# Attention, routing and two MLPs on one core: one group of mixes per step, score tiles 3 and 0 next to each other

## The edit

TensorE's step is put in another order. All four parts of a pair's mix stand together, two steps after its scores. Score tile 3 is the last thing of a step and tile 0 the first of the next; tiles 1 and 2 stand together. The transposes of tiles 1 to 3 move into the following step, and the q of pair n+2 is transposed in step n instead of that of pair n+1. ScalarE's and VectorE's steps are put in matching orders, steps -1 to 3 and the last ones get orders of their own, and GpSimd does `over_rms` and `squares` ahead of `x_squares` and two of the four weight sums in each step. Waits are added where an order no longer implies them.

```diff
             for n in range(-2, PAIRS):
-                load_v(0, n + 1)
+                load_v(0, n)
@@ GpSimd
                         first_weight_sums(nc, c, pool, 4 * step + 1)
+                    else:
                         last_weight_sums(nc, c, pool, 4 * step + 2)
             def step(it, n):
-                x_squares(it, n - 3)
                 if n != -2:
                     over_rms(it, n + 2)
                     squares(it, n + 3)
+                x_squares(it, n - 3)
                 weight_quarters(it, n)
@@ VectorE, the step of the loop (the branches for steps -1, 1, 2, 3 and 24 are left out)
-                row_max(it, n, 0)
-                row_max(it, n, 1)
-                low(it, n + 1, 0, QL, QH, q_lo, q_hi)
-                b_copy(it, n - 1, 3)
-                if n > -1:
-                    sums(it, n + 2, 0)
-                    sums(it, n + 2, 1)
-                low(it, n + 1, 1, KL, KH, k_lo, k_hi)
-                row_max(it, n, 2)
-                x_rows_out(it, n - 2)
-                row_max(it, n, 3)
-                logits(it, n - 2)
-                b_copy(it, n, 1)
+                sums(it, n + 2, 0)
+                row_max(it, n, 0)
+                sums(it, n + 2, 1)
...
+                    low(it, n + 1, 0, QL, QH, q_lo, q_hi)
+                    b_copy(it, n - 1, 1)
+                    low(it, n + 1, 1, KL, KH, k_lo, k_hi)
+                    row_max(it, n, 1)
+                    row_max(it, n, 2)
+                    logits(it, n - 2)
+                    b_copy(it, n - 1, 3)
+                    x_rows_out(it, n - 2)
                 over_den(it, n - 1)
                 pair_squares(it, n - 3)
+                row_max(it, n, 3)
@@ ScalarE, the step of the loop
+                    exp_head(it, n, 0, 0)
+                    a_copy(it, n - 1, 1)
+                    exp_head(it, n, 0, 1)
...
+                        high(it, n + 1, 1, KH, k_hi, k_turned)
+                    a_copy(it, n - 1, 2)
+                    out_T(it, n - 2)
+                    b_copy(it, n - 1, 2)
+                    a_copy(it, n - 1, 3)
+                    exp(it, n, 1)
...
+                    exp(it, n, 2)
+                    b_copy(it, n, 0)
...
+                        high(it, n + 2, 0, QH, q_hi, q_turned)
                 exp(it, n, 3)
+                if at != PAIRS - 1:
+                    a_copy(it, n, 0)
@@ TensorE; turn_a and turn_b are the two halves of turn_probs
-                scores(it, n, 0)
...
-                scores(it, n, 1)
...
-                turn_probs(it, n - 1, 2)
-                turn(it, n + 1, 0)
-                turn_probs(it, n - 1, 3)
-                mix(it, n - 2, 2)
-                mix(it, n - 2, 3)
...
-                    turn(it, n + 1, 1)
-                turn_probs(it, n, 0)
-                scores(it, n, 2)
-                scores(it, n, 3)
...
-                turn_rows(it, n - 2)
-                route(it, n - 2)
-                turn_probs(it, n, 1)
-                mix(it, n - 1, 0)
-                mix(it, n - 1, 1)
+                if at == 1:
+                    scores(it, n, 0)
+                    keep_busy(tqk, 7)
+                    scores(it, n, 1)
+                    turn_probs(it, n - 1, 2)
+                    turn(it, n + 1, 0)
+                    turn_probs(it, n - 1, 3)
+                    scores(it, n, 2)
+                    turn_a(it, n, 0)
+                    turn(it, n + 1, 1)
+                    turn_b(it, n, 0)
+                    scores(it, n, 3)
+                    return
+                scores(it, n, 0)
+                for i in range(NT):
+                    mix(it, n - 2, i)
+                turn_probs(it, n - 1, 1)
+                turn(it, n + 1, 0 if at in (2, 3) else 1)
+                turn_probs(it, n - 1, 2)
+                scores(it, n, 1)
+                scores(it, n, 2)
+                turn_a(it, n - 1, 3)
+                if at in (2, 3):
+                    turn(it, n + 1, 1)
+                    turn_b(it, n - 1, 3)
+                    turn_a(it, n, 0)
+                    route(it, n - 2)
+                else:
+                    route(it, n - 2)
+                    turn_b(it, n - 1, 3)
+                    turn_a(it, n, 0)
                 turn_rows(it, n - 2)
-                route(it, n - 2)
-                turn_probs(it, n, 1)
-                mix(it, n - 1, 0)
-                mix(it, n - 1, 1)
+                if at != 2:
+                    turn(it, n + 2, 0)
+                turn_b(it, n, 0)
+                scores(it, n, 3)
@@ TensorE, behind step 23
+            turn_probs(0, last, 1)
+            mix(0, last - 1, 0)
+            mix(0, last - 1, 1)
             turn_probs(0, last, 2)
```

More of the change, by code:

```diff
@@ L405, in weight_corners @@
                     load_corners(sp, 1, w_l2, c.raw0, c.raw0_in)
-                elif n >= 0 and n % 2 == 0:
+                elif n >= 0 and n % 2 == 1:
                     sp.wait_ge(c.w_sum, 4 * step)
@@ L530, in _ @@
             over_rms_of(nc.gpsimd, 0, 1).then_inc(first_normed[1], 1)
-            pipeline(step, -2, PAIRS, pool, {-2: emb_norm, 1: lambda: constants(nc, c, r, pool), 21: logits_early,
+            pipeline(step, -2, PAIRS, pool, {-2: emb_norm, 3: lambda: constants(nc, c, r, pool), 21: logits_early,
                                             22: shift_early})
@@ L602, in logits @@
                     dve.wait_ge(routed, p + 1)
+                    dve.wait_ge(den_step, 2 * p + 2)
                     over = rden[:, s, :, :].unsqueeze(3).to_broadcast([P, 2, NT, E])
@@ L622, in over_den @@
                         dve.wait_ge(routed_out, p - 1)
+                        dve.wait_ge(x_ready, p - 1)
                     nc.vector.tensor_scalar(rden[:, s, :, :], den[:, s, :, :], 1e-9, None, ALU.add).then_inc(den_step, 1)
@@ L651, in step @@
                     return
-                row_max(it, n, 0)
-                row_max(it, n, 1)
-                low(it, n + 1, 0, QL, QH, q_lo, q_hi)
-                b_copy(it, n - 1, 3)
-                if n > -1:
+                at = n if isinstance(it, int) else None
+                if at == -1:
+                    low(it, 0, 0, QL, QH, q_lo, q_hi)
+                    low(it, 0, 1, KL, KH, k_lo, k_hi)
+                    return
+                if at == 1:
+                    row_max(it, n, 0)
+                    row_max(it, n, 1)
@@ new lines, in step @@
+                    row_max(it, n, 3)
+                    over_den(it, n - 1)
+                    return
+                sums(it, n + 2, 0)
+                row_max(it, n, 0)
+                sums(it, n + 2, 1)
+                if at in (2, 3):
+                    b_copy(it, n - 1, 1)
+                    low(it, n + 1, 0, QL, QH, q_lo, q_hi)
+                    row_max(it, n, 1)
+                    row_max(it, n, 2)
+                    b_copy(it, n - 1, 3)
+                    low(it, n + 1, 1, KL, KH, k_lo, k_hi)
+                    logits(it, n - 2)
+                    x_rows_out(it, n - 2)
+                elif at == PAIRS:
+                    b_copy(it, n - 1, 3)
+                    x_rows_out(it, n - 2)
+                    logits(it, n - 2)
+                else:
+                    low(it, n + 1, 0, QL, QH, q_lo, q_hi)
+                    b_copy(it, n - 1, 1)
+                    low(it, n + 1, 1, KL, KH, k_lo, k_hi)
+                    row_max(it, n, 1)
+                    row_max(it, n, 2)
+                    logits(it, n - 2)
+                    b_copy(it, n - 1, 3)
+                    x_rows_out(it, n - 2)
@@ L665, in step @@
                 over_den(it, n - 1)
                 pair_squares(it, n - 3)
+                row_max(it, n, 3)
+                if at == PAIRS - 1:
+                    b_copy(it, n, 1)
             def emb_scale():
@@ L846, in _, with exp_head @@
         def _(act):
-            def exp(it, n, j):
+            def exp_head(it, n, j, h):
                 if there(it, n):
@@ L853, in exp @@
                         act.wait_ge(den_step, 2 * p - 2)
[L854 to L857, removed]
+                    nc.scalar.activation(PR[:, h, j, :], sc[j % 2][0:P, h, 0:S], ACT.Exp,
+                                         bias=negmax[:, s, j, h:h + 1],
+                                         accum_out=den[:, s, h, j:j + 1]).then_inc(exped, 1)
+            def exp(it, n, j):
+                for h in range(2):
+                    exp_head(it, n, j, h)
             def a_copy(it, n, j):
@@ L873, in high @@
                 if there(it, n):
-                    act.wait_ge(turned, 2 * it + n + 1)
+                    p = 2 * it + n
+                    act.wait_ge(turned, p + 1)
+                    if there(it, n - 2):
+                        act.wait_ge(scored, 4 * p - 4)
                     nc.scalar.activation(HI[:, n % 2, :], turn_bank(it, n, i)[:, 0:S], ACT.Copy, scale=gains[:, i:i + 1]).then_inc(done, 1)
@@ L883, in out_T @@
                         act.wait_ge(routed, p)
```

(98 more changed lines are left out.)

## What the kernel has to compute

```python
def rmsnorm(x, g):
    rms = np.sqrt(np.mean(x * x, axis=-1, keepdims=True) + 1e-06)
    return x / rms * g
q_n, k_n = (rmsnorm(q, g_q), rmsnorm(k, g_k))
scores = 1.0 / np.sqrt(64) * np.matmul(q_n, k_n.transpose(0, 1, 3, 2))
attn = np.exp(scores - np.max(scores, axis=-1, keepdims=True))
attn = attn / (np.sum(attn, axis=-1, keepdims=True) + 1e-09)
x = np.matmul(attn, v)              # heads side by side: rows of 768
# then, for each of 1792 rows:
#   expert = argmax(x / |x| @ (emb / |emb|).T / tau), gate = its softmax weight
#   y = gate * relu(x @ w1[expert]) @ w2[expert]
#   out = sigmoid(y @ w_gate) * (y @ w_val) @ w_out
```

## Baseline

| | us |
|---|---|
| measured, median of 3 (lowest to highest) | 1116.33 (1115.69 to 1116.85) |
| the profiled execution | 1115.16, span 1113.7 |
| TensorE busy in the stretch 56 to 280 | all of it, clock 1.00 |
| VectorE busy in 140 to 168 (28 us) | 23.70 |
| ScalarE busy in 140 to 168 | 22.05 |
| GpSimd busy in 140 to 168 | 24.67 |
| TensorE busy in 0 to 28, in 28 to 56, in 280 to 308 | 24.18, 27.30, 25.15 |

### One profiled run, no edit

How to read it: one execution, slowest core, us unless ns; L and a number is a source line. 1 busy time by engine, 2 the same in 40 slices (tenths; PEclk the granted TensorE clock), 3 DMA queues, 4 the chain that set the end, 5 groups by cost and what they waited for, 6 DMA issues and landing times. The chain is left out here.

```text
span 1113.7 us, 22135 instructions
## 1 busy us (share of the span) xinstructions
PE 1093.4 (98%) x7402; PEld 974.3 (87%) x7403; DVE 767.3 (69%) x1409; ACT 609.0 (55%) x1445; POOL 360.6 (32%) x361
## 2 busy tenths in 40 slices
PE   8999999999989999999999899999999999999997
PEld 7666666666689999999999899999999999999997
DVE  7788888887785655565557875575579674674762
ACT  6878878788765655565556752341344442441440
POOL 6987888878420111011105103010012002000002
PEclk9999999999999999999999999999999999999999
DMA  4465645544247876787577341331331334331312
GB/s 129 121 175 173 197 144 145 167 145 124 71 125 209 216 194 172 206 214 198 166 199 195 93 141 45 114 106 51 107 107 44 114 107 149 108 107 49 111 41 99
DMA packets 207780, 149.66 MB, mean 134 GB/s; under 512 B 12446, under 2 KB 203550, under 8 KB 207718
## 3 DMA queue, kind: packets, MB, share of 16 engines
q1 hardware_dynamic: 203910, 133.80, 42.7%
q0 software_dynamic: 3568, 14.82, 4.4%
q10 hardware_dynamic: 240, 0.23, 0.1%
HBM read 128.29 MB, written 20.53 MB: 134 GB/s over the span
## 5 line engine op out<-in xcount | busy, mean ns | idle before, releaser
L2175 PE MATMUL qb<-BH,l_WH 128*128 128x448 f32 x504 | 184.7, 366 | 0.6 <-DVE quads L1981 0.6
L2176 PE MATMUL qb<-BL,l_WH 128*128 128x448 f32 x504 | 184.1, 365 | 0.0
L2177 PE MATMUL qb<-BH,l_WL 128*128 128x448 f32 x504 | 184.0, 365 | 0.0
L1877 ACT ACTIVATE l_WH<-stream 128x384 fp32r<-128x384 f32 x209 | 100.5, 515 | 124.5 <-PE ob L2198 102.3
L2113 POOL TENSOR_TENSOR quads<-quads 128x448 f32<-128x448 f32 x24 | 30.7, 1278 | 377.5 <-DVE quads L1981 377.5
L1981 DVE TENSOR_TENSOR quads<-qb,quads 128x448 f32<-128x448 f32 x168 | 100.0, 619 | 63.6 <-PE qb L2177 62.6
L1977 DVE TENSOR_TENSOR l_WL<-stream,l_WH 128x384 fp32r<-128x384 f32 x209 | 121.9, 601 | 20.0 <-ACT l_WH L1877 20.0
L855 ACT ACTIVATE PR<-sc,negmax 112x448 f32<-112x448 f32 x192 | 121.1, 645 | 14.0 <-DVE negmax L564 12.6
L1711 PE MATMUL yb<-HH,W2H 128*128 128x256 f32 (+1 forms) x384 | 113.1, 294 | 0.4 <-DVE W2L L1651 0.4
L2196 PE MATMUL ob<-l_WH,GH 128*128 128x384 f32 x336 | 112.5, 335 | 0.4 <-DVE Y L2061 0.4
L2198 PE MATMUL ob<-l_WH,GL 128*128 128x384 f32 x336 | 112.3, 334 | 0.0
(11 more groups left out here) (279 smaller groups left out, 2538.9 us busy)
## 6 DMA issues: line engine op xcount, KB each, us to landing
raw<-in_moe_w_dram SPq DMA_DIRECT2D x68, 384.0 KB, 5.2
stream<-in_moe_w_dram SPq DMA_DIRECT2D x48, 512.0 KB, 4.7
stream<-w_sums SPq DMA_DIRECT2D x92, 192.0 KB, 2.4
w_sums<-Sb SPq DMA_DIRECT2D x12, 768.0 KB, 6.5
stream<-in_moe_w_out_dram SPq DMA_DIRECT2D x48, 192.0 KB, 2.3
stream<-in_moe_w_val_dram SPq DMA_DIRECT2D x36, 192.0 KB, 2.7
stream<-in_moe_w_gate_dram SPq DMA_DIRECT2D x33, 192.0 KB, 2.6
raw<-in_q_dram SPq DMA_DIRECT2D x24, 224.0 KB, 3.2
```

The costliest lines, as they stand in the source:

```text
L2175: nc.tensor.matmul(bank, wh, bh, start=(k == 0), stop=False)
L2176: nc.tensor.matmul(bank, wh, bl, start=False, stop=False)
L2177: mm = nc.tensor.matmul(bank, wl, bh, start=False, stop=(k == 2))
```

## Expected

TensorE was taken to bound the loop; 4.2 us gained from joined mixes less 1 us lost in the entry gave 3.2 us, so 1113.1 us, range 1109 to 1117.5.

## On the chip

Slower: a run takes 2.0% more time than it did.

The kernel became slower: 1138.17 us, median of 4 (1134.98 to 1142.34), against 1116.48 us for the kernel before (median of 4, one run more than in the table above); the ratio is 1.0195, 95% interval 1.0181 to 1.0209. The profiled execution took 1138.13 us.

What follows compares the result with a forecast made beforehand.

Steps and rivals of the forecast that it cites:

- TensorE bounds the loop: Loop, stretch 56 to 280: TensorE busy throughout, one step 11.77 us, so only a shorter TensorE stream can gain.
- one to two microseconds of slack per step: Loop: ScalarE, VectorE and GpSimd each have one to two microseconds to spare in every step.
- the copies and exps arrive 0.3 to 0.5 us early: Loop, new order with old durations: copies and exps come 0.3 to 0.5 us before TensorE needs them; few new waits.
- One block of 16 mixes saves 0.21 us per step against two of 8: TensorE's loop: 3.23 us instead of 3.44 per step, over about 20 steps (4 to 23) a gain of 4.2 us.
- The entry costs 1 us: First steps: step 1's mixes (1.72 us) return exposed at the end, TensorE already waits 0.70 us around step 2; 1 us lost.
- The strongest way to the other side: GpSimd's 5.41 us chain to scaled q and k: late VectorE sums make TensorE wait 0.4 us per step, ending near 1120 us.
- The later stages pass the difference on: Behind the attention: later stages start when it ends, so they should pass on the 3.2 us gain.
- The 3 us that were forecast: Whole kernel: net gain of 3.2 us, from 4.2 us in the loop less 1 us in the entry.

## Afterwards

### Why the prediction was wrong

**The main cause: two orders that are each harmless were tied into one loop through two engines.** GpSimd was given the squares of x behind the scaling and squaring of the next q and k, and VectorE was given the sum of those squares ahead of the maximum of score tile 3, with the next sums of squares of q and k behind it. GpSimd needs these sums to begin. One round, read from the trace, is 8.3 us on GpSimd and 4.1 us on VectorE, handovers included: 12.4 us, longer than TensorE's own 11.5 us, and so it became the step. With nothing but the squares of x put back in front on GpSimd, the step fell from 12.5 to 11.5 us and the time from 1138.17 to 1124.99 us; with GpSimd left alone and only the sum moved behind the maximum on VectorE, the step fell the same and the time to 1124.54 us (one run). 13.2 us hang on this loop; against the kernel before it cost 10.7 us between the score maxima of pairs 4 and 22, since the opened loop is also a little shorter than the old one (a step of 11.54 us against 11.73).

**The second cause is the entry.** In steps 2 and 3 q and k pass one after the other through one PSUM bank, each by transpose (TensorE), high part (ScalarE) and low part (VectorE), and the routing waits for the end of that chain; the change started the chain behind the long block of mixes. TensorE stood 1.9 us in each of the two steps, and its granted clock, 1.00 until then, was 0.68 in the stretch from 44 to 48 behind the first wait and 0.50 from 60 to 64 behind the second; a block of mixes took 3.96 us (at 47.35) instead of 3.23. With only these two steps reordered the time fell by 5.6 us to 1132.61 us, and in these stretches the clock stayed at 1.00. The Trainium skill, "TensorE: Matmul & The Clock Gate", section "What's actually happening", knows two states of the clock, 1.2 and 2.4 GHz, the lower one behind idleness. The trace agrees in the two levels, 1.00 and 0.50, and has a wait of 1.9 us ahead of each fall.

Point by point:

- *TensorE bounds the loop, the other engines have one to two microseconds of slack per step, and followed the copies and exps arrive 0.3 to 0.5 us early.* This step failed. The busy times were about right, and over the whole span they hardly changed (VectorE 767.3 to 776.1 us, GpSimd 360.6 in both). But slack in busy time says nothing of a round of waits that goes through two engines: in each step GpSimd stood 2.1 us waiting for VectorE and VectorE 0.9 us for GpSimd, and ScalarE's copy behind the mixes came 0.97 us too late for TensorE. The prediction names neither the squares of x nor their sum, whose producer the diff had moved behind two others.
- *One block of 16 mixes saves 0.21 us per step against two of 8.* Right for the step, in part by luck. With the loop opened the mean step was 11.54 us over 14 steps, against 11.73 before (15 steps, 93.16 to 269.06): 0.19 us. But the 0.21 came from lengths whose ends are modelled. From the start of a block to the start of TensorE's next instruction it is 1.65 us before, so 3.30 for two, and 3.15 to 3.23 for the one block: 0.07 to 0.15 us. The rest lies in small shares elsewhere in the new order.
- *The entry costs 1 us.* Mis-sized: the maximum of pair 4's last score tile came 9.8 us late. The prediction counted only the mixes that are missing from step 1, and no wait in steps 2 and 3. Of the 9.8 us, 7.6 went with the reordered steps 2 and 3.
- *The strongest way to the other side is GpSimd's chain, which lets TensorE wait 0.4 us for q in each step and gives 1120 us.* The right engine and the wrong edge: TensorE shows no wait for GpSimd in the loop; VectorE does, 0.9 us per step, and the step grew by 0.75 us, not 0.2. The 1120 us were 18 us too low: some 7 us in the loop, where 4 were priced and 10.7 measured, and the rest mostly in the entry.
- *The later stages pass the difference on.* Right here: 21.2 us at the first expert matmul, 21.7 us between the medians.

With both causes mended (the squares of x first on GpSimd, steps 2 and 3 reordered) the kernel takes 1117.04 us beside 1117.22 for the kernel before (0.9998, 0.9989 to 1.0008). The 3 us that were forecast did not arrive. In one profiled execution each, the maximum of the last score tile came 0.95 us later than before at pair 4 (67.54 instead of 66.59) and 1.49 us earlier at pair 22, and the first expert matmul started 0.96 us earlier; the medians show none of it. One step of the loop still took 12.52 us; in it a small addition on VectorE took 1.80 us instead of 0.88 and ended right behind an instruction of GpSimd, but no edit tested this. The split of GpSimd's weight sums over two steps was not tried alone.

A gap that repeats in every step on the engine that should be full was the sign to follow. The Trainium skill, "Perfetto Trace Analysis", section "Optimization Strategy", says that such a gap can mean too few buffers for the next tile. Here it did not: TensorE's gap of 0.97 us per step went away with an order of instructions, and no buffer was added.

### What to carry to other kernels

When a change reorders a software pipeline, list for every instruction that moved what it waits for and what waits for it, and look for rounds that leave an engine and come back to it a step later; the longest round is a lower limit of the step, whatever the busy shares say (here 12.4 us, with VectorE, ScalarE and GpSimd busy for only 75 to 84% of the stretch 140 to 168). Such a round can be cut at different edges (here on GpSimd or on VectorE, to the same step), so move the instruction that nobody is in a hurry for (here a sum that is used only at the end of the attention) behind the one that the critical engine needs. Cost the special first steps by themselves: here a lower clock came on top of TensorE's waits there.

### What was unexpected in the hardware

The price of a short wait in the entry: behind each wait of 1.9 us matmuls ran at the lower clock for some microseconds (a pair of score matmuls started every 0.37 us, 46.47 to 46.84, where it is 0.20 at the full clock, 53.82 to 54.02). After the first wait they slowed only some 2 us after TensorE had resumed (from 45.4 us), after the second at once. The two waits, 3.8 us together, went with 7.6 us of delay.

And a small VectorE instruction that ends with GpSimd's: the addition of 112x8 ahead of the reciprocal (L626 in the changed kernel) took 0.16 us in two steps with GpSimd idle (275.10 and 286.52 in the kernel with both edits), but 0.81 to 0.88 us in most steps of the loop, and up to 1.80. In all of these it ended at most 0.04 us behind the end of a GpSimd instruction. What ties the two was not tested.
